# Nine dummy products, sliced pair sums and an earlier product with the values, in an attention and two MLPs on one core

**Profiler page.** One profiled execution on the slowest core, in us unless ns is written; L12 is line 12 of the kernel. 1 busy time (PEld: TensorE's weight loads), 2 busy tenths in 40 slices (PEclk: granted clock), 3 DMA queues, 4 the chain that ended last, 5 costly groups with the idle time before them and its releaser, 6 DMA issues.

```text
span 629.1 us, 10688 instructions
## 1 busy us (share of the span) xinstructions
PE 612.3 (97%) x3972; PEld 568.6 (90%) x3972; DVE 428.1 (68%) x697; ACT 323.9 (51%) x622; POOL 170.3 (27%) x223
## 2 busy tenths in 40 slices
PE   7789999999999999999999999999999999999997
PEld 7468889999999998889898899999999989898986
DVE  3688667667753449877777689999543597666643
ACT  5485554445433327555555467776332375555542
POOL 4474612021210203322220545662200222222200
PEclk9799999999999999999999999999999999999999
DMA  8998913312311121222222162222313023222102
GB/s 242 191 230 149 213 50 94 79 28 80 93 51 51 52 68 50 68 68 73 64 71 66 49 198 67 68 68 71 97 54 115 0 72 97 67 68 68 33 2 100
DMA packets 96210, 53.90 MB, mean 86 GB/s; under 512 B 33760, under 2 KB 90336, under 8 KB 95968
## 3 DMA queue, kind: packets, MB, share of 16 engines
q1 hardware_dynamic: 95728, 52.44, 31.8%
q10 hardware_dynamic: 432, 0.79, 0.3%
HBM read 50.07 MB, written 3.15 MB: 85 GB/s over the span
## 4 chain that ended last, share of the span: by engine, by line
PE 86%; DVE 4%; ACT 3%; POOL 3%; issue 2%; DMA 2%; SPq 0%; DVEq 0%; POOLq 0%; ACTq 0%
PE bank L929 11%; PE bank L933 11%; PE bank L931 11%; PE bank L872 10%; PE bank L874 10%; PE bank L873 10%; PE bank L1038 7%; PE bank L1037 7%; PE bank L1036 7%; PE bank L856 1%; DMA k_rows<-in_k_dram 1%; POOL sm L608 1%; PE bank L836 1%; PE bank L807 1%; PE bank L817 1%
## 5 line engine op out<-in xcount | busy, mean ns | idle before, releaser
L1696 DVE TENSOR_TENSOR h_lo<-pd,h_hi 128x384 fp32r<-128x384 f32 x112 | 71.0, 635 | 27.8 <-ACT h_hi L1423 13.9
L1038 PE MATMUL bank<-y_hi,h_lo 128*128 128x512 f32 x192 | 75.5, 393 | 0.0
L1037 PE MATMUL bank<-y_lo,h_hi 128*128 128x512 f32 x192 | 75.4, 393 | 0.0
L1036 PE MATMUL bank<-y_hi,h_hi 128*128 128x512 f32 x192 | 75.3, 392 | 0.0
L696 POOL TENSOR_TENSOR ws_raw<-x_raw 128x256 f32<-128x256 f32 x16 | 11.8, 740 | 209.2 <-PE bank L933 127.6
L872 PE MATMUL bank<-h_hi,z_hi 128*128 128x384 f32 x192 | 64.9, 338 | 0.0
L874 PE MATMUL bank<-h_hi,z_lo 128*128 128x384 f32 x192 | 64.5, 336 | 0.0
L873 PE MATMUL bank<-h_lo,z_hi 128*128 128x384 f32 x192 | 64.5, 336 | 0.0
L1290 ACT CAST h_hi<-pd 128x384 fp32r<-128x384 f32 x48 | 24.7, 514 | 44.2 <-DVE pd L1726 32.3
L1407 ACT COPY part<-bank 128x384 f32<-128x384 f32 x48 | 22.9, 478 | 43.3 <-PE bank L933 42.2
L1038 PEld LDWEIGHTS bank<-y_hi,h_lo 128*128 128x128 f32 x192 | 36.0, 188 | 8.2
(11 more groups left out here) (207 smaller groups left out, 1719.1 us busy)
## 6 DMA issues: line engine op xcount, KB each, us to landing
x_raw<-in_moe_w_in_dram SPq DMA_DIRECT2D x32, 256.0 KB, 3.4
y_raw<-in_moe_w_out_dram SPq DMA_DIRECT2D x32, 256.0 KB, 2.7
x_raw<-in_moe_w_gate_dram SPq DMA_DIRECT2D x24, 256.0 KB, 3.6
y_raw<-in_moe_w_val_dram SPq DMA_DIRECT2D x24, 256.0 KB, 3.3
z_raw<-in_moe_w_out_dram SPq DMA_DIRECT2D x16, 384.0 KB, 3.6
k_rows<-in_k_dram SPq DMA_DIRECT2D x8, 384.0 KB, 5.3
qn<-in_q_dram SPq DMA_DIRECT2D x12, 256.0 KB, 7.7
vw_early<-in_v_dram SPq DMA_DIRECT2D x12, 192.0 KB, 5.3
```

Of the source, the lines that this page charges most:

```text
L1036: nc.tensor.matmul(AB[t][:], a_hi, w_hi, start=begins, stop=False, skip_group_check=True)
L1037: nc.tensor.matmul(AB[t][:], a_hi, w_lo, start=False, stop=False, skip_group_check=True)
L1038: last = nc.tensor.matmul(AB[t][:], a_lo, w_hi, start=False, stop=ends, skip_group_check=True)
L1696: nc.vector.tensor_tensor(dst, full, high.bitcast(f32), ALU.subtract).then_inc(done, 1)
```

**Starting point.**

- median of 3 runs: 630.75 us (629.68 to 631.12)
- the profiled execution, its own time: 630.87 us
- its span: 629.1 us
- mean granted TensorE clock: 0.994 of full speed
- TensorE busy: 612.3 us (97%)
- VectorE busy: 428.1 us (68%)
- ScalarE busy: 323.9 us (51%)
- GpSimd busy: 170.3 us (27%)

**Computes.**

```python
def _attn_ref(q, k, v):                       # B, H, S, D = 2, 8, 768, 64
    k_sum = k.reshape(B, H, 24, 32, D).max(axis=3)
    v_sum = v.reshape(B, H, 24, 32, D).mean(axis=3)
    scores_l = scale * q @ k.transpose(0, 1, 3, 2)          # kept where |i - j| < 16
    scores_s = scale * einsum('bhsd,bhnd->bhsn', q, k_sum) + log(32)
    a = softmax(concatenate([where(mask_l, scores_l, -1e9), scores_s], -1))
    return a @ concatenate([v, v_sum], axis=2)

def reference(...):
    x = attention as 1536 tokens x 512
    xn = x / rms(x) * rms_g                                 # first MLP, 512 -> 1536 -> 512
    x = (silu(xn @ w_gate) * (xn @ w_val)) @ w_out
    h = x @ w_in                                            # second MLP, 512 -> 2048 -> 512
    return (h - tanh(h)) @ w_out2
```

**Modification.** Three things. Nine dummy products are issued between tile 0's scores and tile 1's. The pair sums of v are made by three VectorE instructions in place of one, each of a third of the columns, and the block sums on TensorE wait for one slice at a time. On TensorE the products with the values of tile 5 stand ahead of the second half-projection `gate(0, 1, 0)`, and on VectorE `normalise(5)` moves ahead of `gated(0, 0, 0)`, `split_y(1)` and `arrange_k(1, 2)`.

```diff
             def block_sums():
-                pe.wait_ge(v_paired, 1)
                 pe.wait_ge(ind_done, 1)
                 for m in range(ROWS // 2):
+                    pe.wait_ge(v_paired, m + 1)
                     last = nc.tensor.matmul(TX[WIN:KEYS, :], ind[:, m, :], v_rows[:, :, 2 * m * D:(2 * m + 1) * D],
                                             start=m == 0, stop=m == ROWS // 2 - 1)
...
             scores_in_place()
+            keep_clock_up(9)
             scores(1)
             block_sums()
...
                 if T >= 2:
                     transpose_x(T - 2)
+                weigh_values(T, 0)
+                weigh_values(T, 1)
                 if T == TPB - 1:
                     gate(0, 1, 0)
-                weigh_values(T, 0)
-                weigh_values(T, 1)
...
             def pair_values():
                 dve.wait_ge(v_rows_in, 16)
                 rows = v_rows[:, :, :].rearrange("p h (m two d) -> p m two h d", two=2, d=D)
-                nc.vector.tensor_tensor(rows[:, :, 0], rows[:, :, 0], rows[:, :, 1], ALU.add).then_inc(v_paired, 1)
+                for m in range(ROWS // 2):
+                    nc.vector.tensor_tensor(rows[:, m, 0], rows[:, m, 0], rows[:, m, 1], ALU.add).then_inc(v_paired, 1)
...
             arrange_k(1, 1)
+            normalise(TPB - 1)
             gated(0, 0, 0)
             split_y(1)
             arrange_k(1, 2)
-            normalise(TPB - 1)
             scale_x(TPB - 2)
```

**Outcome.** Change in run time: -0.29%.

| | before | after |
|---|---|---|
| median of 8 runs each | 630.31 us (628.63 to 631.17) | 627.78 us (627.31 to 629.02) |
| ratio, with 95% interval | | 0.9971 (0.9959 to 0.9982) |
| the profiled execution, its own time | 630.87 us | 627.61 us |
| its span | 629.1 us | 625.7 us |
| mean granted TensorE clock | 0.994 | 1.0 |

The changed kernel is faster: by 2.53 us between the medians, and by the ratio by 0.18 to 0.41%, that is 1.1 to 2.6 us, with 1.8 us in the middle.

The account below looks back on a forecast made before the run. TensorE, 97% busy and full from about 70 us, with waits and the clock bounding the attention prologue; 630.75 - 3.4 - 0.3 = 627.05 us, called 627.2 us with a little for lost overlap, range 626.3 to 629.4 us.

Parts of the forecast that it names:

- the first place: 16 to 25 us: TensorE idles before tile 1's scores and its clock falls to 0.50; filling the gap was to give 3.4 us.
- the second place: 52 to 65 us: TensorE's work only reordered, products with the values 2.2 us sooner, tile 4's gap closes: 0.3 us less.
- The dummies take 1.25 us and fit in the gap: Before tile 1's scores: nine products at about 0.14 us end near 17.1 us, before 18.11, leaving 1.0 us idle.
- If the clock stays up, 3.4 us less: 16 to 25 us: scores take half of 1.88 us, block sums half of 4.81, ending near 21.6 us, not 25.1.
- slicing costs VectorE some 0.2 us: Pair sums of v: slicing adds some 0.2 us, but the first slice is ready near 19.2 us, when the scores end.
- the block sums take half of 4.81 us: TensorE after tile 1's scores: with the clock up, the block sums take 2.4 us from 19.2 us.
- The clock as the only carrier of those 3.4 us: 16 to 25 us: the 3.4 us was forecast from scores and block sums taking half their time if the clock stays up.
- If the clock falls all the same, about 630.2 us: Case for 16 to 25 us: the clock falls despite the dummies, and the kernel takes about 630.2 us.
- The tile-5 order gives 0.3 us: 52 to 65 us: VectorE runs without its 0.72 us wait, reaches tile 4's scaling about 0.3 us sooner: 0.3 us less.
- DMA landings look early enough: After the block sums end 3.4 us sooner: DMA landings were judged early enough; no size given.

**Why the prediction was right, and which steps missed.**

The prediction said 627.2 us (626.3 to 629.4) against 630.75; measured were 627.78 against 630.31 us, a ratio of 0.9971 (0.9959 to 0.9982). Direction and range held. The sum was 3.7 us of gain; 2.5 us came between the medians, and 1.8 us by the ratio. The mechanism of the first place was right, with its size too large. In the second place 0.73 us came where 0.3 was forecast, but 0.55 us was given back later, which was not forecast at all: that these two nearly cancel is luck.

**The main cause is the clock between 16 and 25 us.** In the kernel before, TensorE idled 2.3 us ahead of tile 1's scores, its granted clock went to 0.50 (1.2 of 2.4 GHz) and stayed there for 6.8 us in both traces; tile 1's scores (1.88 us) and nearly all of the block sums (4.8 us) ran in it. In the changed kernel the clock is 1.00 throughout, and the stretch from tile 1's scores to the next transposition takes 4.35 instead of 6.89 us. With the nine dummy products alone, and nothing else changed, the clock stayed at 1.00, this stretch took 4.83 us, and the kernel took 628.72 against 629.74 us, a ratio of 0.9980 (0.9966 to 0.9994). Over 110 runs, the mean granted clock was 0.999 or 1.000 in each of 40 with the dummies and at most 0.997 in each of 70 without. From 60 us on TensorE is nearly full, so the gain can reach the end: with the dummies alone the span counted from tile 1's scores was 609.0 instead of 611.0 us. The time shows less, 1.0 us, in part since the kernel before does not always have the long low stretch: 7 of those 35 runs had a mean clock of 0.997, which goes with 3.4 us at the low level, and took 628.83 us, the other 28 took 630.07 us. So the length of the low stretch alone, in unchanged code, goes with 1.2 us, and it is the long stretch whose removal the times show; against the seven short ones the dummies gain nothing that can be told.

- *"The dummies take 1.25 us and fit in the gap":* they took 2.27 us. The row with six records was three products, since each product shows as two; one is 0.25 us. They fit all the same: the scores began 0.25 us behind VectorE's last read of the bank, as before. The idle time left was about 0.1 us, not 1.0.
- *"If the clock stays up, 3.4 us less":* 2.54 us, 0.86 less than forecast, and the mis-sized terms are these. The largest is "slicing costs VectorE some 0.2 us". The three slices took 2.98 us against 1.75 for the one instruction, 1.2 us more; the second was late, TensorE idled 0.28 us for it, and from the first block sum to the transposition it took 3.18 us where the unsliced sums take 2.69 us at full clock: 0.49 us. Next is "the block sums take half of 4.81 us", 2.4 us: they take 2.69 us at full clock, 0.29 us more, in part because the last of their six records had run at full clock already in the kernel before (0.59 us, the others 1.0 to 1.1). The last 0.08 us is in the scores.
- *Why the slices were slow:* GpSimd worked at the same time. In single records of the changed kernel (L1649 the slices, L608 GpSimd's centring, 0.99 us elsewhere, L627 its window copies, 0.50 us elsewhere):

```profile
17.66 0.68 DVE L1649 TENSOR_TENSOR v_rows<-v_rows 128x512 f32<-128x512 f32 x1
17.82 1.36 POOL L608 TENSOR_TENSOR sm<-sm,mx 128x480 f32<-128x480 f32 x1 [0.26 <-DVE mx L1667]
18.26 1.47 DVE L1649 TENSOR_TENSOR v_rows<-v_rows 128x512 f32<-128x512 f32 x1
19.13 0.96 POOL L627 COPY kwin<-kT 128x384 f32<-128x384 f32 x1
19.66 0.98 DVE L1649 TENSOR_TENSOR v_rows<-v_rows 128x512 f32<-128x512 f32 x1
20.04 0.97 POOL L627 COPY kwin<-kT 128x384 f32<-128x384 f32 x1
```

The same slice takes 0.68, 1.47 and 0.98 us. The ends alternate, at 18.34, 19.18, 19.73, 20.09, 20.64 and 21.01 us, each behind the one before by 0.13 to 0.15 us less than that instruction takes undisturbed: it looks as if the two engines took turns. With the one long pair sum only GpSimd was held up (its centring took 2.43 us); cut into slices, VectorE lets GpSimd in between and waits as well. The second slice began 0.60 us behind the first, which took 0.68 us, so by an estimate from these rows three undisturbed ones would have taken 0.60 + 0.60 + 0.68 = 1.9 us, and the 0.2 us of the forecast would have been right. No run moved GpSimd's work away, so this reading rests on the rows alone. The Trainium skill ("GPSIMD Engine Reference", Specifications) says that GpSimd's SBUF interfaces are shared with VectorE, with contention where a VectorE instruction has two SBUF inputs; the pair sum is such an instruction, and this trace agrees, with 2.43 us for GpSimd's centring beside it and 0.99 us elsewhere.
- *The clock as the only carrier of those 3.4 us:* it carries most. Dummies alone took 2.06 us off the stretch, dummies and slices together 2.54, so at full clock the slices are worth 0.48 us. Without dummies their worth can't be read from the traces. Both traces with slices and no dummies have 5.31 us for the stretch, 1.58 less than in the first trace of the kernel before, but with a low stretch of 3.4 us and not 6.8, and this is not the work of the slices: the length varies in unchanged code. By the mean granted clock, 10 of 48 runs of the kernel before had the short stretch too, and 15 of 22 runs with slices and no dummies had the long one.
- *"If the clock falls all the same, about 630.2 us":* that is 0.55 us less than the kernel before. The changed kernel without the dummies took 628.57 against 629.74 us, a ratio of 0.9979 (0.9964 to 0.9994). The forecast, a ratio of 0.9991, lies in this interval, so it is not shown to be wrong. By the times alone the dummies inside the change are not shown either, since this interval overlaps that of the change.
- *"The tile-5 order gives 0.3 us":* 0.73 us to the first transposition of the second element's k, and with the order put back the stretch was 9.19 again against 8.48. The step that was mis-sized is the gap, read as the 0.30 us wait of the row. The transposition of tile 4 now begins 0.16 us ahead of the modelled end of the product before it (54.87 and 54.69 + 0.34 us), so the gap was 0.46 us. Another 0.22 us lies between the products, which follow one another more closely in the new order: from the transposition of tile 3 to the last product ahead of that of tile 4 it is 5.77 instead of 5.99 us. The last 0.05 us is behind it.
- *"DMA landings look early enough":* this held up to 60 us and failed past it. ScalarE waited 0.4 us for the third gate column, and TensorE 0.5 us behind it at 82 us, so that 0.55 us of the lead was given back. How late this column lands varies: the wait was 0 in one profile of the kernel before and 2.5 us in another, and that other one had the longest span of the eight traces, 630.6 us. With two loads of w_out (0.77 MB) issued behind it instead of ahead, there was no wait in the trace, the 0.55 us stayed, and the kernel took 627.51 us, a ratio of 0.9960 (0.9946 to 0.9974). This agrees with a DMA backlog as the cause of the loss but doesn't show it: the times don't separate this kernel from the changed one (0.9971, 0.9959 to 0.9982), and the changed kernel without the dummies had no wait in its trace either, with the loads in their old order.

The difference of the two traced spans, 3.4 us, looks like a better match to the forecast of 3.7 and is not: 0.8 us of it is k landing sooner in one of the runs. How much of the tile-5 order's 0.7 us is left at the end stays open. The changed kernel with the old order had a DMA wait of 1.3 us in its trace, and its ratio, 0.9984 (0.9967 to 1.0001), overlaps that of the change.

**What to carry to other kernels.**

Where a short stretch of idle lets TensorE's clock fall, fill it: here nine dummy products kept the clock up in 40 runs of 40. How long the clock stays low otherwise is not a property of the code alone, so two traces of each kernel can agree and still mislead. Before the length in a trace is put down to an edit, look at the mean granted clock of all runs, which shows the same two lengths without a trace. A VectorE instruction cut into slices is not cut for free when GpSimd runs beside it. And when TensorE's work moves earlier by microseconds, check the landings with the least slack, in more than one profile, since a single one may show none of the wait.

**What the runs showed of the hardware.**

- In the two traces of the kernel before the clock fell 1.8 and 1.3 us into the 2.3 us of idle (at 17.6 us, idle from 15.8, and at 16.16, idle from 14.85) and stayed low for 6.8 us. In the two traces with slices and no dummies it fell only when tile 1's scores had run for 0.4 and 0.6 us (at 17.7 and 18.7 us) and stayed low for 3.4 us. TensorE's work up to the fall is the same in all four, so the slices can't have made the fall late. TensorE was busy from the scores on, but for 0.27 us ahead of the block sums in the two traces of the kernel before. What decides between the two lengths is not shown.
- An f32 product of 128 by 128 shows as two records and takes 0.25 us at full clock when many follow one another (2.27 us for nine). One of 512 columns also shows as two, which start 0.43 us apart at full clock (dummies alone) and 0.85 us apart at half (the kernel before): 0.87 and 1.7 us for the product.
- A pair sum on VectorE, with both inputs in SBUF, and GpSimd's work beside it held each other up: the centring took 2.43 instead of 0.99 us beside the one long pair sum, each window copy 0.96 instead of 0.50 us beside the slices, and one of three equal slices 1.47 instead of 0.68 us.
- The start of tile 1's scores, which follows the landing of k, varied by 1.6 us between the profiled runs, from 16.49 to 18.12 us. The two distances read ahead of 60 us repeated within 0.03 us for the same code, but for the one with the low clock in the kernel before (6.89 and 6.65 us), where spans differed by microseconds.
